# Half of the one-hot lanes of a list move to ACT, with one function set and fewer filler products

**Trace summary.** How to read it: one execution, slowest core, us unless ns; L and a number is a source line. 1 busy time by engine, 2 the same in 40 slices (tenths; PEclk the granted TensorE clock), 3 DMA queues, 4 the chain that set the end, 5 groups by cost and what they waited for, 6 DMA issues and landing times.

```text
span 705.0 us, 13709 instructions
## 1 busy us (share of the span) xinstructions
PE 643.2 (91%) x4167; PEld 570.9 (81%) x4167; DVE 379.4 (54%) x742; ACT 293.0 (42%) x503; POOL 206.9 (29%) x227
## 2 busy tenths in 40 slices
PE   5797884699999999999999999998699999999993
PEld 4676774389999999999999999985478888788882
DVE  2676686736355535536355534531645668566631
ACT  2355662024343434334243433424154566545620
POOL 0638770130240605133240604203013133231230
PEclk8899996599999999999999999999699999999997
DMA  9999995036272654719272653888436859567230
GB/s 198 216 243 244 286 301 202 5 98 209 67 211 85 148 184 86 250 51 252 66 202 102 138 200 69 227 292 199 136 127 193 263 166 332 171 195 256 43 58 2
DMA packets 98034, 119.37 MB, mean 169 GB/s; under 512 B 57572, under 2 KB 57700, under 8 KB 97968
## 3 DMA queue, kind: packets, MB, share of 16 engines
q1 hardware_dynamic: 80432, 94.04, 44.7%
q0 software_dynamic: 10464, 23.83, 15.9%
q10 hardware_dynamic: 7072, 0.71, 0.7%
HBM read 103.22 MB, written 23.34 MB: 180 GB/s over the span
## 4 chain that ended last, share of the span: by engine, by line
PE 76%; SPq 8%; DVE 5%; DMA 4%; issue 3%; ACT 1%; POOL 1%; DVEq 0%; POOLq 0%; ACTq 0%
PE bank L841 21%; PE bank L835 21%; PE bank L946 18%; SPq L516 5%; PE bank L683 3%; PE bank L824 2%; PE bank L804 2%; SPq L531 2%; PE bank L733 2%; PE bank L962 1%; DMA out<-y_sb,ix_put 1%; PE bank L745 1%; PE bank L716 1%; DVE col_val L1672 1%; DMA xg<-x_moe,ix_take 1%
## 5 line engine op out<-in xcount | busy, mean ns | idle before, releaser
L1515 DVE TENSOR_TENSOR w_lo<-stage,w_hi x120 | 141.7, 1221 | 22.9 <-ACT w_hi L1070 22.1
L1070 ACT CAST w_hi<-stage x120 | 119.6, 1047 | 9.5 <-PE bank L946 9.4
L841 PE MATMUL bank<-unit_hi,w_hi 128*128 128x416 f32 x256 | 92.6, 362 | 0.0
L835 PE MATMUL bank<-tok_hi,w_hi 128*128 128x416 f32 x256 | 90.5, 353 | 0.2 <-issue 0.2
L1766 DVE SCALAR_TENSOR_TENSOR unit_lo<-bank,unit_hi 128x416 fp32r<-128x416 f32 x64 | 37.9, 592 | 97.4 <-ACT unit_hi L1156 97.4
L841 PE MATMUL bank<-unit_lo,w_hi 128*128 128x416 f32 x256 | 90.1, 352 | 0.0
L841 PE MATMUL bank<-unit_hi,w_lo 128*128 128x416 f32 x256 | 89.7, 351 | 0.0
L835 PE MATMUL bank<-tok_hi,w_lo 128*128 128x416 f32 x256 | 89.7, 351 | 0.0
L1156 ACT ACTIVATE unit_hi<-bank 128x416 fp32r<-128x416 f32 x64 | 33.2, 519 | 130.1 <-PE bank L835 130.1
L1360 POOL DMA_INDIRECT x_moe<-rows_out,ix_put x32 | 59.1, 1847 | 57.5 <-DVE rows_out L1754 36.0
L1338 POOL COPY ix_take<-take_ix 128x4 int32 (+1 forms) x9 | 1.7, 185 | 197.2 <-PE bank L804 172.5
(11 more groups left out here) (168 smaller groups left out, 1101.9 us busy)
## 6 DMA issues: line engine op xcount, KB each, us to landing
stage<-in_moe_w SPq DMA_DIRECT2D x128, 512.0 KB, 5.8
v_win<-in_v SPq DMA_DIRECT2D x24, 192.0 KB, 6.6
x_moe<-rows_out SPq DMA_DIRECT2D x12, 260.5 KB, 5.5
x_att<-x_sb POOLq DMA_DIRECT2D x12, 256.0 KB, 5.5
x_part<-x_moe SPq DMA_DIRECT2D x4, 768.0 KB, 8.8
rows_in<-x_part SPq DMA_DIRECT2D x12, 256.0 KB, 4.2
out<-x_moe SPq DMA_DIRECT2D x4, 768.0 KB, 8.8
late_raw<-in_v SPq DMA_DIRECT2D x6, 384.0 KB, 7.0
```

Of the source, the lines that this page charges most:

```text
L835: last = eng.matmul(ps_unit[f % 2][:, 0:W], w, x, start=(i == 0), stop=(i == len(mine) - 1))
L841: last = eng.matmul(ps_out[chunk][:, 0:W], w[:, WC // 2 + f, chunk * P:(chunk + 1) * P], h[:, f % UNITS, :], start=(f == 0 and i == 0), st ...
L1070: eng.copy(piece(w_hi[n % SETS], j), stage[:, j, :]).then_inc(s_hi, 1)
L1515: eng.tensor_tensor(piece(w_lo[n % SETS], j), stage[:, j, :], piece(w_hi[n % SETS], j).bitcast(F32), ALU.subtract)\
```

**Old kernel.**

| what | before |
|---|---|
| median of 3 runs | 705.81 us (704.91 to 710.12) |
| the profiled execution, and its span | 706.86 us, 705.0 us |
| PE, DVE, ACT, POOL busy | 91%, 54%, 42%, 29% |
| chain that ended last: PE, SP's queue, DVE, DMA | 76%, 8%, 5%, 4% |
| twelve `keep_busy` transposes before the last tile of the router | from 110.56 us, 2.59 us |
| granted clock 111 to 112, 113 to 114, 120 to 130, 150 to 160 us | 0.50, 1.00, 0.50, 1.00 |
| last of the first four gathers is issued | 143.06 us |
| first product of the experts, layer 1 | 148.92 us |
| granted clock 500 to 510, 510 to 520, 520 to 530 us | 0.60, 0.89, 1.00 |

**Reference program.**

```python
x = attention(q, k, v)                        # 2 x 768 tokens, 8 heads of 64 -> (1536, 512)

noisy = x @ w_gate + log1p(exp(x @ w_noise)) * noise        # layer 1, 8 experts
top2 = the two largest of noisy; top2_w = softmax of them
for e in range(8):
    for k in range(2):
        mask = top2[:, k] == e
        out[mask] += top2_w[mask, k, None] * (relu(x[mask] @ w1[e]) @ w2[e])

do_compute = x @ w_skip > 0                                 # layer 2, on layer 1's output
e_idx = argmax(x @ w_gate); gate_w = its softmax probability
out = x; out[e_idx == e] += gate_w * (relu(x @ w1[e]) @ w2[e])   # where do_compute
```

**Change tried.** ACT makes the lanes of every second entry of layer 1 and of the second group of layer 2 (`by_act`) as relu(1 - (lane - p)^2), in two activations; DVE makes the other lanes and all column values; TensorE waits for both. ACT loads the function set `natural_log_exp_and_others` by name at the beginning. The filler products are 16 where they were 21, 3 where they were 5 and 12 where they were 24; twelve `keep_busy` transposes at the end of attention are gone. DVE gives the first leave for the gates (`gate`) at the program's beginning, and TensorE waits for the lists' second half (`s_route`) ahead of layer 2's experts.

```diff
@@ -357,6 +357,9 @@
         s_mask = sem("s_mask")
         s_rank = sem("s_rank")
         s_hot = sem("s_hot")
+        s_lane = sem("s_lane")
+        s_far = sem("s_far")
+        s_near = sem("s_near")
         s_list = sem("s_list")
         s_listed = sem("s_listed")
         s_counted = sem("s_counted")
@@ -495,6 +498,9 @@
         GROUPS = (((0, NT),), ((0, NT // 2), (NT // 2, NT)))
         group_no = {mg: i for i, mg in enumerate((m, g) for m in range(2) for g in GROUPS[m])}
+        by_act = [2 * t + 1 for t in range(NT)] + [2 * NT + t for t in range(GROUPS[1][1][0], NT, 2)]
         block = keep.enter_context(nc.Block())
         def gt_place(t):
@@ -683,7 +689,7 @@
                     eng.matmul(ps[:], w_hi[0][:, 0, 0:P], w_hi[0][:, 0, :], start=True, stop=True)
-            IDLE = {0: 16, 1: 8, 2: 8, LAST - 2: 4, LAST - 1: 8}
+            IDLE = {0: 16, 1: 8, 2: 8}
             def scores(t):
                 b = t // TPB
@@ -786,6 +792,8 @@
                 for i in range(picks * group[0], picks * group[1]):
                     at = i + m * 2 * NT
                     eng.wait_ge(s_hot, at + 1)
+                    if at in by_act:
+                        eng.wait_ge(s_near, by_act.index(at) + 1)
                     eng.matmul(ps_list[:, 0:NCOL], lane_hot[at % HR][:], col_val[at % HR][:],
                                start=(i == 0), stop=(i == picks * NT - 1)).then_inc(s_list, 1)
@@ -886,11 +894,11 @@
                 eng.wait_ge(s_counted, 1)
                 eng.reg_load(counts, todo_i[0:1, 0:E])
                 eng.wait_ge(s_first, PIECES // 2)
-                keep_warm(21, ps_turn)
+                keep_warm(16, ps_turn)
                 for t in range(PARTS):
                     eng.wait_ge(s_take[t], 16)
                     turn_x(0, t, ps_out[t])
-                    keep_warm(5 if t == PARTS - 1 else 3, ps_turn)
+                    keep_warm(3, ps_turn)
                 eng.wait_ge(s_last_gates, 2)
                 for e in range(E):
                     if e == 0:
@@ -923,8 +931,10 @@
                 eng.wait_ge(s_counted, m + 1)
                 eng.reg_load(counts, todo_i[0:1, 0:E])
-                keep_warm(24, ps_y)
+                keep_warm(12, ps_y)
                 turn_x(0, 0)
+                eng.wait_ge(s_route, m + 1)
                 for e in range(E):
                     n = m * E + e
                     hi, lo = w_hi[n % SETS], w_lo[n % SETS]
@@ -1005,9 +1015,7 @@
                     router_logits(t)
                 if 0 <= s - PV_LAG < STEPS:
                     times_v(s - PV_LAG)
-                if s == STEPS:
-                    eng.wait_ge(s_masked, STEPS)
-                keep_busy(IDLE.get(s, 0), ps_gate if s < STEPS else ps_score[0])
+                keep_busy(IDLE.get(s, 0), ps_gate)
                 for job in at_step.get(s, []):
                     do_job(job)
             for t in (NT - 2, NT - 1):
@@ -1081,6 +1089,8 @@
                           allow_slow_non_contiguous=True)\
                .then_inc(s_router, 16)
             eng.dma_start(noise_sb[:], noise.rearrange("(t p) e -> p t e", p=P)).then_inc(s_router, 16)
+            eng.preload_act_table_set("natural_log_exp_and_others")
             for job in at_step[-1]:
                 if job[0] not in ON_DVE:
                     empty_job(eng, job, eng.copy)
@@ -1110,6 +1120,29 @@
                 rows = (x_dram, x1_dram)[m][t0 * P:t1 * P, D:ROW]
                 eng.dma_start(rows.rearrange("(t p) e -> p t e", p=P), gates[:, t0:t1, :])\
                    .then_inc(s_gates, 16)
+            def lanes(m, group):
+                eng.wait_ge(s_lane, group_no[m, group] + 1)
+                t0, t1 = group
+                picks = (2, 1)[m]
+                mine = [at for at in by_act if picks * t0 <= at - 2 * m * NT < picks * t1]
+                def nearness(at):
+                    eng.wait_ge(s_far, by_act.index(at) + 1)
+                    eng.activation(lane_hot[at % HR][:], lane_hot[at % HR][:], ACT.Relu, scale=-1.0,
+                                   bias=1.0).then_inc(s_near, 1)
+                for i, at in enumerate(mine):
+                    t, pick = divmod(at - 2 * m * NT, picks)
+                    if at >= HR:
+                        eng.wait_ge(s_list, at - HR + 1)
+                    eng.activation(lane_hot[at % HR][:], lane_h[:], ACT.Square, scale=-1.0,
+                                   bias=lane_f[:, pick, t:t + 1]).then_inc(s_far, 1)
+                    if i:
+                        nearness(mine[i - 1])
+                nearness(mine[-1])
             def empty_x1(t):
@@ -1240,6 +1273,7 @@
             first, second = GROUPS[1]
             weights(0, GROUPS[0][0])
             store_gates(0, GROUPS[0][0])
+            lanes(0, GROUPS[0][0])
             first_mixture()
             for t in range(NT + 1):
                 if t < NT:
@@ -1252,6 +1286,7 @@
                     store_gates(1, first)
             weights(1, second)
             store_gates(1, second)
+            lanes(1, second)
             second_mixture()
@@ -1657,7 +1692,7 @@
                                                   float(PARTS * P - W), rank_f[:, mine, tiles],
                                                   ALU.mult, ALU.add))
                 eng.scalar_tensor_tensor(lane_f[:, mine, tiles], block_f[:, mine, tiles], float(-P),
-                                         near[:, mine, tiles], ALU.mult, ALU.add)
+                                         near[:, mine, tiles], ALU.mult, ALU.add).then_inc(s_lane, 1)
                 then(eng.tensor_tensor(col_f[:, mine, tiles], block_f[:, mine, tiles],
                                        first_f[:, mine, tiles], ALU.add))
                 if t1 == NT:
@@ -1667,8 +1702,9 @@
                         at = m * 2 * NT + t * picks + i
                         if at >= HR:
                             eng.wait_ge(s_list, at - HR + 1)
-                        eng.tensor_scalar(lane_hot[at % HR][:], lane_h[:], lane_f[:, i, t:t + 1],
-                                          None, ALU.is_equal)
+                        if at not in by_act:
+                            eng.tensor_scalar(lane_hot[at % HR][:], lane_h[:], lane_f[:, i, t:t + 1],
+                                              None, ALU.is_equal)
                         eng.tensor_scalar(col_val[at % HR][:], column_h[:], col_f[:, i, t:t + 1],
                                           c("number")[:, t:t + 1], ALU.is_equal, ALU.mult)\
                            .then_inc(s_hot, 1)
@@ -1688,7 +1724,6 @@
             def first_mixture():
                 S = round_sems
                 eng.sem_inc(S["xte"], 1)
-                eng.sem_inc(S["gate"], 1)
                 eng.sem_inc(S["hte"], 2)
                 for i in range(2):
@@ -1873,6 +1907,9 @@
                             split_piece(n, eng.snap(j, min_val=0, max_val=PIECES - 1))
                             eng.reg_add(j, j, 1)
+            for S in (round_sems, slot_sems):
+                eng.sem_inc(S["gate"], 1)
             eng.memset(zeros, 0.0).then_inc(s_cast, 1)
             eng.memset(gates_next[:], 0.0)
             eng.memset(gates_now[:], 0.0)
```

**Forecast.** TensorE carries 76% of the chain of waits, so savings ahead of the two mixtures arrive almost undiminished. 1.3 + 1.9 + 0.5 + 0.7 + 1.3 - 1.5 - 0.5 = 3.7 us saved, so 702.1 us, range 699.3 to 705.3.

**Outcome.** New time over old: 0.9889, so faster.

| what | before | after |
|---|---|---|
| median | 707.68 us of 4 runs (704.91 to 710.12) | 701.04 us of 4 runs (695.84 to 704.80) |
| ratio after / before, 95% interval | | 0.9889 (0.9844 to 0.9934) |
| profiled execution, and its span | 706.86 us, 705.0 us | 702.24 us, 700.1 us |
| PE, DVE, ACT, POOL busy | 91%, 54%, 42%, 29% | 91%, 54%, 43%, 29% |

The changed kernel is 1.1% faster. Both kernels scatter by 5 to 9 us from run to run, so the totals say that it is faster and not where; the stretches of the traces say where.

A forecast was written before the change was run, and what follows sets the result against it.

The forecast's parts named there:

- Function set: First routing, between ACT's Exp and Ln: one set loaded at the beginning removes a 1.28 us load; 1.3 us saved.
- Lanes on ACT: List entries: ACT takes 12 of 24 lanes in the first routing, 3 of 6 in the second; 1.9 and 0.5 us saved.
- barely: List entries: ACT, at an estimated 0.6 us a lane against DVE's 0.6 us a pair and starting 1.1 us earlier, keeps up.
- Layer 2's fillers: Layer 2's first gather: fewer fillers free 1.3 us, but real products at the lower clock give back about 1.5 us.
- twelve end before it rises, PE then idles: Layer 2's start: twelve fillers end before the clock rises; some 4 us of real products run at 1.2 GHz, losing about 1.5 us.
- The gather's 4.6 us: Layer 2's first gather: issued at 509.33, it lands 4.6 us later, at 513.9, so 1.3 us are free.
- Layer 1's fillers: Layer 1's start: five fewer fillers free over 1 us, but the last gather's landing limits the experts' gain to about 0.7 us.
- Transposes at the end of attention: Before the last router products: without twelve transposes the turn may start 1.2 us earlier, yet half speed loses about 0.5 us net.
- The strongest way to the other side: Both mixtures begin on the low clock and ACT's pairs stall the list: 4 us lost per layer, 709 us; slower 0.04.

The follow-up runs named there:

- the repeated comparison: The changed kernel run again, with one register clamp more on SP and on DVE, against the kernel before: 700.13 us, ratio 0.9913 (0.9887 to 0.9940).

**Why the prediction was right in direction and too small.**

The forecast was 3.7 us saved, from 705.81 to 702.1 us, in a range of 699.3 to 705.3. Measured were 6.6 us, from 707.68 to 701.04. The time lies only 1.1 us from the forecast because the kernel before came out 1.9 us higher in the comparison than the forecast had it, which was luck. "Faster by over 1%" had a chance of 0.06 against 0.90 for "within 1%"; the ratio 0.9889 lies in the first, its interval (0.9844 to 0.9934) in both.

The main cause is work taken off a chain on which TensorE and DVE waited for each other: the function set, 1.27 us; the lanes given to ACT, 1.95 and 0.49 us; and at layer 2's start twelve of 24 fillers together with an earlier gather, 2.1 us on average of eight traces (list to first product 7.4 us where it took 9.5). That makes 5.8 us of the 6.6 us between the medians, and of the 6.2 us (4.2 to 8.0) of the repeated comparison. The rest of the change about cancels: layer 1's start gained 0.7 us on average and the missing transposes at the end of attention lost 0.9, both from values that scatter by about as much.

Function set. The forecast had 1.3 us. From the Exp to DVE's first score operation it took 1.97 and 1.98 us in the two traces with the load and 0.69 or 0.70 in the six without: right. The kernel before loaded a set a second time, 1.28 us from 117.23 us, on its way back from Ln; that one lay off the chain, since from the first score operation to the first list entry it took 9.28 us before and 9.30 after. The Trainium skill ("ScalarE: Activation LUTs", What ACT_TABLE_LOAD costs) gives 1283 ns for the load and 1380 ns of drain with every switch; the trace agrees with the load, 1.28 us, and shows nothing of the drain here, since taking the load away gave back 1.27 us.

Lanes on ACT. The forecast had 1.9 and 0.5 us, if ACT keeps up "barely". The lists took 7.74 and 2.26 us with ACT's lanes and 9.70 and 2.75 with them back on DVE: right. ACT kept up with room, 0.49 us a lane where 0.6 was estimated; ahead of its fifth lane it waited 0.28 us for a free pair of the ring, and from there on it went at the list's pace, 0.6 us a lane.

Layer 2's fillers: the term that was mis-sized. The forecast had 1.3 us for the shorter wait and 1.5 us given back, because "twelve end before it rises, PE then idles", so nothing in sum (-0.2 us); it was 2.1 us gained and nothing given back. Three steps failed.

First, the landing. The gather's 4.6 us was the median of all fifteen gathers of layer 2, of which many run beside the loading of weights; in the kernel after, two of those (issued at 525.49 and 550.52 us) took 6.3 and 5.8 us, and three that met no loading at first (506.55, 537.52 and 563.33 us) 3.5 to 3.7. The first gather runs alone; the transfers in that stretch of the kernel before (us from issue to landing last):

```profile
xg<-x_moe,ix_take POOLq DMA_INDIRECT x1, 3.5
```

So the rows were there at 509.33 + 3.5 = 512.8 us, 2.2 us before their turn at 515.05, and not at 513.9; after the change it is 3.5 us too.

Second, the forecast put the moved leave for the gates at nothing. GpSimd waits for it ahead of the gather, and with it given at the program's beginning the gather is issued 2.14 us after the list where it was 2.94. With twelve fillers put into the kernel before and the leave where it was, the gather ended the wait and list to first product took 7.76 us, so the fillers alone gave 2.2 of the 9.93; the five traces with both changes have 7.0 to 7.7, so the leave adds 0 to 0.75 us, by when the clock rises. With 24 fillers it adds nothing, because the fillers end the wait.

Third, TensorE hardly idled and no product of the experts ran at the lower clock. Twelve fillers at the lower clock take 5.46 us and begin 0.8 us after the list, so they end 6.2 us after it, while the gather lands 5.6 us after it (2.1 us to its issue, 3.5 to its landing). With the moved leave, fillers that ran at the lower clock throughout ended behind the gather; where the clock rose some 3 us after the first of them, TensorE waited 0.5 or 0.6 us. That twelve can end before the clock rises was right: it rose up to 6.0 us after the first filler. But the turn of the rows and their rounding on ACT lie between the last filler and the first product and take 1.1 us or more, and the clock had risen in every trace before that product, once by no more than 0.9 us. Busy time by engine in stretches of the kernel after (us; then the granted clock, the DMA share and GB/s):

```profile
core 0: us, PE busy (x) PEld busy (x) DVE busy (x) ACT busy (x) POOL busy (x), PEclk, DMA share, GB/s
...
509.00:510.00 1.00, 1.00 (x3) 0.71 (x3) 0.00 (x0) 0.00 (x0) 0.00 (x0) 0.50 0.44 175
510.00:511.00 1.00, 1.00 (x6) 0.73 (x4) 0.00 (x0) 0.00 (x0) 0.00 (x0) 0.60 0.00 0
511.00:512.00 1.00, 0.33 (x3) 0.11 (x2) 0.13 (x2) 0.59 (x1) 0.00 (x0) 1.00 0.00 0
512.00:513.00 1.00, 1.00 (x5) 0.82 (x6) 0.71 (x3) 0.87 (x1) 0.18 (x1) 1.00 0.02 8
```

The reader should see 0.50 while the last fillers run, a rise in 510 to 511, and 1.00 from the first product at 511.89. In all six traces with twelve fillers the rest of layer 2 took 187.4 to 188.9 us, with 24 it took 187.7 and 188.7: nothing was given back.

Layer 1's fillers. The forecast had 0.7 us. The two first traces show 0.2 us lost, and over all traces the list to the first expert product took 12.4 us with 16 fillers and 13.0 with 21. The size is about right, but it holds the moved leave too, by which the first of the four gathers is issued 2.2 us after the list and not 2.7, and it is not secured, because the rise of the clock moves more than five fillers do: 21 took 6.36, 6.46 and 7.84 us, 16 took 5.36 to 6.71. Three fillers behind the last turn instead of five gained nothing: before, 1.95 us passed from that turn to the first expert product, after, 1.92, of which TensorE stood 0.67 us waiting for DVE.

Transposes at the end of attention. The forecast had 0.5 us lost. With them the stretch to the Exp took 4.5 us on average, without 5.4, in three traces of four 5.61: right in direction and mechanism, the loss nearer 0.9 us. The turn starts earlier, and the 16 router products then take 2.95 us (the first trace of the changed kernel) and 3.24 us (its second) at half speed instead of 1.75. With the transposes alone put back the kernel took 698.39 us, ratio 0.9861 to the kernel before where the changed kernel had 0.9889 and 0.9913; the intervals overlap, so that it is the better kernel is likely and not shown.

The strongest way to the other side, ACT stalling the lists and both mixtures beginning on the low clock, did not come: in the trace of the changed kernel no product of a list waits for ACT, and both layers' first products ran at a granted clock of 1.00.

What stays open: layer 2's first to second group of logits took 8.6 to 8.8 us in three traces and 7.3 in five. In the 8.65 us of the kernel before, eight products took 1.87 us at half clock; after, 1.04 us (timelines before, then after):

```profile
493.34 1.87 PE L755 MATMUL bank<-xt_b,wgate 128*9 128x128 f32 x8
```

```profile
492.66 1.04 PE L761 MATMUL bank<-xt_b,wgate 128*9 128x128 f32 x8
```

All three slow ones had the twelve transposes 380 us earlier, and none of the four without them was slow, which argues for a link; but the kernel before with twelve of its fillers gone had the transposes too, and took 7.33 us. So there is no fixed link, and eight traces can't tell a weak one from chance. Whether 1.3 us of the 4.9 us between the first two traces are the change's is open. The 2.15 us that attention took longer are probably not: over the traces it ended between 108.3 and 112.8 us, and the lowest and the highest are the changed kernel's.

**What to carry to other kernels.**

Size a filler by when the awaited transfer lands in its own stretch, not by the median over all stretches, and count it at the clock that it will run at: fillers at the lower clock take twice as long (0.45 against 0.23 us here), and half as many cover the same wait. Where two things end a wait in turn, look at the second before shortening the first: an early leave for a semaphore was worth nothing while 24 fillers ran and up to 0.75 us with twelve. An engine that is idle beside a chain of small alternating operations can take one kind of them even if it needs two operations for each, if a ring lets it run ahead. Where runs scatter by 1%, cut the span at common events and compare the stretches: a part worth 0.5 us stood out where no total could show it, the same within 0.01 us in each trace.

**What the runs showed of the hardware that was not expected.**

Behind layer 1's list the rise of TensorE's clock came some 6 us after the first filler in the first trace of the changed kernel and some 4 us after it in the second, with the same instructions ahead of it; the other kernels had it from 3 to 6 us after. So 16 fillers took from 5.36 to 6.71 us. The Trainium skill ("TensorE: Matmul & The Clock Gate", Part 1: The HAM clock gate) says that what decides on the clock does not start with the kernel, so the point of a rise depends on where the first product falls. The traces agree that it scatters, but here by some 3 us in all (2.9 to 6.0 us after the first filler) and not by the 0.5 us to either side that the page gives; the measurement decides. The page's figure is for a steady run of products from the first on, and here the list's short products run ahead of the fillers, so a part of the difference may lie there; no run separates it.

The same twelve transposes, put in to keep the clock up, cost 2.5 to 2.8 us where it had fallen and 1.46 us where it had not, and in both cases the router products behind them took 1.75 us.
